# Output products of two token tiles of one expert as a two-by-two block product with seven block products

### What is the reference?

```python
def _moe2_ref(x, w_gate, w_output_gate, w1, w2):      # x 4352 x 512, w1 8 x 512 x 1024, w2 8 x 1024 x 512
    logits = x @ w_gate
    e_idx = np.argmax(logits, axis=1)
    ...
    for e in range(E):
        mask = e_idx == e
        if not mask.any():
            continue
        h = np.maximum(x[mask] @ w1[e], 0.0)
        ye = h @ w2[e]
        out[mask] = gate_w[mask, None] * eom[mask, e, None] * ye
```

### What was edited?

Tiles become pairs of 128-row halves: 256 rows of one expert, each expert's rows padded to a multiple of 256. With the hidden values A (256 x 1024) and `w2` B (1024 x 512) each cut in two by two blocks, the output is made of seven block products of 128 x 512 x 256 (Winograd's form) in place of eight: four matmuls of 256 columns each. VectorE makes four sums of quarters of `w2` for every pair (`t1` to `t4`, 128 x 1024 values each), four sums of hidden quarters (`s1` to `s4`, 128 x 512 each, two of them with the maximum with zero of the fourth quarter in the same instruction), and five sums of products (128 x 256 each), which form the output in SBUF. ScalarE copies two products and applies the maximum with zero to three hidden quarters. The small products take 256 columns. The gate is multiplied into the 32 coefficients before the transpose, not into the output.

```diff
...
-ST = NT + NE - 1
+TS = 2 * P
+LIVE = ROWS // TS
+ST = LIVE + NE - 1
...
-        hT = [a[:, 1024 * q:1024 * (q + 1)].rearrange("p (c t) -> p c t", c=CF) for a in (z3, parts) for q in range(2)]
-        ysb = [z3[:, 2 * W + 512 * q:2 * W + 512 * (q + 1)] for q in range(2)]
+        ysb = [[z3[:, 512 * (2 * q + d):512 * (2 * q + d) + 512] for d in range(2)] for q in range(2)]
...
-        cT = [lgT, extra[:, CD * P:CD * P + P]]
+        cT = extra[:, CD * P:CD * P + TS]
+        c4 = [extra[:, UNIT - TS + P * d:UNIT - TS + P * d + P] for d in range(2)]
...
+        a11, a12, a22, s1, s2, s3, s4 = [half_at[2 * i:2 * i + 2] for i in range(7)]
+        t1, t2, t3, t4 = [[parts[:, 1024 * (4 * q + i):1024 * (4 * q + i) + 1024].rearrange("p (c n) -> p c n", c=4)
+                           for q in range(2)] for i in range(4)]
...
-        pC = [bank[6][:, 0:P], bank[7][:, 0:P]]
-        pY = bank[4:6]
+        pC = bank[6][:, 0:TS]
+        pH = hid[:, :].rearrange("p (k c d t) -> p k c d t", k=2, c=4, d=2)
+        z_a, z_b, z_c = bank[7][:, 0:TS], bank[4][:, 0:TS], bank[5][:, 0:TS]
...
-                                     None, bounds_check=last_out, oob_is_err=False).then_inc(y_out[q % 2], 16)
-
-            def step(t, q, first=False):
-                for d in (0, 1) if q % 2 == 0 else ():
-                    with live_tile(e, live, t + d + 4):
-                        if not isinstance(t, int) or t + d + 4 < ST:
-                            gather(t + d + 4, q + d)
-                scatter(t, q, first and t < 2)
+                e.indirect_dma_start(out, bass.IndirectOffsetOnAxis(ap=rows_to[:, 2 * q + d:2 * q + d + 1], axis=0),
...
+                with live_tile(e, live, t + 1):
+                    if exists(t + 1):
+                        rows_out(t + 1, 1 - q)
+                scatter(t, q, 1)
+                scatter(t, q, 0)
 
             def tile_out(t):
-                e.wait_ge(y_out[t % 2], 16 * (t // 2 + 1))
+                e.wait_ge(y_out[t % 2], 32 * (t // 2 + 1))
 
             for t in range(4):
                 gather_row(t, sidx[:, t:t + 1])
             e.wait_ge(texp_ready, 3)
-            live = e.value_load(texp[0:1, ST:ST + 1], min_val=NT, max_val=ST)
+            live = e.value_load(texp[0:1, ST:ST + 1], min_val=LIVE, max_val=ST)
+            rows_out(0, 0)
...
                 for h in range(2):
                     for g in range(4):
-                        mm = e.matmul(bank[g][:, GW * p + P * h:GW * p + P * h + P],
-                                      gNow[p][32 * g:32 * g + 32, P * h:P * h + P],
-                                      cT[p][32 * g:32 * g + 32, :], start=True, stop=True)
+                        mm = e.matmul(bank[g][:, TS * h:TS * h + TS], gNow[q][32 * g:32 * g + 32, P * h:P * h + P],
+                                      cT[32 * g:32 * g + 32, :], start=True, stop=True)
                 mm.then_inc(hid_psum, 1)
 
-            def output_free(t, at, wait=True):
-                e.wait_ge(relu_a, t + 1)
-                e.wait_ge(relu_v, t + 1)
-                if wait:
-                    e.wait_ge(y_copied, t - 1)
+            def product(to, left, right, add=False):
+                for c in range(4):
+                    mm = e.matmul(to, left[:, c, :], right(c), start=(c == 0 and not add), stop=(c == 3),
+                                  skip_group_check=True)
+                mm.then_inc(prod_psum, 1)
+
+            def step(t, q):
+                at = position(t)
+
+                def kept(k, n):
+                    return lambda c: arena[:, bass.ds(at * UNIT + (4 * k + c) * DM + TS * n, TS)]
+
+                def made(tile):
+                    return lambda c: tile[:, c, :]
+
+                at_least(e, a_ready, t, q, 3, 1)
+                at_least(e, za_copied, t, q, 2, 0)
                 e.wait_ge(v2_ready, at + 1)
-
-            def output(at, q):
-                for c in range(CF):
...
+                product(z_a, a11[q], kept(0, 0))
+                with live_tile(e, live, t + 1):
+                    if exists(t + 1):
+                        turn_c(t + 1, 1 - q)
+                at_least(e, s_ready, t, q, 4, 3)
+                at_least(e, t_ready, t, q, 4, 2)
+                at_least(e, sums, t, q, 5, 0)
+                product(z_b, s2[q], made(t2[q]))
+                at_least(e, t_ready, t, q, 4, 3)
+                product(z_c, s3[q], made(t3[q]))
+                at_least(e, a_ready, t, q, 3, 3)
+                at_least(e, sums, t, q, 5, 1)
+                product(z_a, a12[q], kept(1, 0), add=True)
+                with live_tile(e, live, t + 1):
+                    if exists(t + 1):
+                        hidden(t + 1, 1 - q)
+                product(z_b, s1[q], made(t1[q]))
+                at_least(e, t_ready, t, q, 4, 4)
+                at_least(e, sums, t, q, 5, 2)
+                product(z_c, a22[q], made(t4[q]))
+                at_least(e, s_ready, t, q, 4, 4)
+                at_least(e, sums, t, q, 5, 3)
+                product(z_b, s4[q], kept(1, 1), add=True)
...
+            def copy_c(t, q):
+                at_least(e, c_psum, t, q, 1, 1)
+                at_least(e, hid_psum, t, q, 1, 0)
+                e.activation(cT[:, :], pC, ACT.Copy).then_inc(c_copied, 1)
+
+            def halves(t, q):
+
+                at_least(e, hid_psum, t, q, 1, 1)
+                at_least(e, prod_psum, t, q, 7, -7)
+                for to, k, d in ((a11[q], 0, 0), (a22[q], 1, 1), (a12[q], 1, 0)):
+                    e.activation(to, pH[:, k, :, d, :], ACT.Relu).then_inc(a_ready, 1)
+
+            def first_product(t, q):
+
+                at_least(e, prod_psum, t, q, 7, 1)
+                at_least(e, y_out[q], t, q, 16, -16 * q)
+                e.activation(ysb[q][0][:, TS:DM], z_a, ACT.Copy).then_inc(za_copied, 1)
+
+            def first_quarter(t, q):
+
+                at_least(e, prod_psum, t, q, 7, 4)
+                e.activation(ysb[q][0][:, 0:TS], z_a, ACT.Copy).then_inc(za_copied, 1)
+
+            def step(t, q):
+                first_product(t, q)
+                with live_tile(e, live, t + 1):
+                    if exists(t + 1):
+                        copy_c(t + 1, 1 - q)
+                        halves(t + 1, 1 - q)
+                first_quarter(t, q)
...
-            e.tensor_scalar(cnti[:, :], pT[:, NT * NE:(NT + 1) * NE], float(P - 1), None, ALU.add).then_inc(route, 1)
+            e.tensor_scalar(cnti[:, :], pT[:, NT * NE:(NT + 1) * NE], float(TS - 1), None, ALU.add).then_inc(route, 1)
             e.wait_ge(route, 11)
-            e.tensor_scalar(cnti[:, :], cnti[:, :], 7, 7, ALU.logical_shift_right, ALU.logical_shift_left)\
+            e.tensor_scalar(cnti[:, :], cnti[:, :], 8, 8, ALU.logical_shift_right, ALU.logical_shift_left)\
...
-            e.tensor_scalar(texp[:, ST:ST + 1], row_end[0:1, NE - 1:NE], 1.0 / P, None, ALU.mult)             .then_inc(texp_ready, 1)
+            e.tensor_scalar(texp[:, ST:ST + 1], row_end[0:1, NE - 1:NE], 1.0 / TS, None, ALU.mult)             .then_inc(texp_ready, 1)
...
+                    e.tensor_scalar(c4[d].rearrange("p (g n) -> p g n", g=4),
+                                    row[2 * q + d][:, 0:NS].unsqueeze(1).to_broadcast([P, 4, NS]),
+                                    row[2 * q + d][:, GATE_W:GATE_W + 1], None, ALU.mult).then_inc(c4_ready, 1)
...
+                at_least(e, hid_psum, t, q, 1, -1)
+                e.tensor_copy(gNow[q], gAll[:, bass.ds(ex * GW, GW)]).then_inc(g_copied, 1)
+
+            def quarters(t):
+
+                src = tpos[0:1, t:t + 1] if isinstance(t, int) else tpos[0:1, bass.ds(t, 1)]
+                at = e.value_load(src, min_val=0, max_val=NE - 1)
+                upper_k, lower_k = [arena[:, bass.ds(at * UNIT + UNIT // 2 * k, UNIT // 2)]
+                                    .rearrange("p (c n) -> p c n", c=4) for k in range(2)]
+                return at, upper_k[:, :, 0:TS], upper_k[:, :, TS:DM], lower_k[:, :, 0:TS], lower_k[:, :, TS:DM]
+
+            def right_sum(t, q, k, b):
+
+                at, b11, b12, b21, b22 = b
+                if k == 0:
+                    e.wait_ge(v2_ready, at + 1)
+                    at_least(e, prod_psum, t, q, 7, -7)
+                    e.tensor_tensor(t1[q], b12, b11, ALU.subtract).then_inc(t_ready, 1)
+                elif k == 1:
+                    at_least(e, t_ready, t, q, 4, 1)
+                    e.tensor_tensor(t2[q], b22, t1[q], ALU.subtract).then_inc(t_ready, 1)
+                elif k == 2:
+                    e.tensor_tensor(t3[q], b12, b22, ALU.subtract).then_inc(t_ready, 1)
+                else:
+                    at_least(e, t_ready, t, q, 4, 2)
+                    e.tensor_tensor(t4[q], b21, t2[q], ALU.subtract).then_inc(t_ready, 1)
+
+            def left_sum(t, q, k):
+
+                a21 = pH[:, 0, :, 1, :]
+                if k == 0:
+                    at_least(e, a_ready, t, q, 3, 1)
```

(228 more changed lines are left out.)

29 lines of the change are left out of this document (9 added, 20 removed).

### Where does the old version spend its time?

The page is one execution under the profiler, slowest core; times in us unless marked ns, Lnnn a source line. Parts: engine busy times, 40 slices in busy tenths (PEclk is TensorE's granted clock), DMA queues, the critical chain, the costliest instruction groups (busy, mean ns, idle before and its releaser), DMA issues.

```text
span 454.1 us, 9573 instructions
## 1 busy us (share of the span) xinstructions
PE 420.6 (93%) x3474; PEld 225.8 (50%) x3475; DVE 133.2 (29%) x358; ACT 130.8 (29%) x337; POOL 125.3 (28%) x199
## 2 busy tenths in 40 slices
PE   7889996899898667999999999999999999999994
PEld 6677874663336334444444444444444444444441
DVE  2589998540004931302210221022102201220100
ACT  4899985311001111212121212121212121212110
POOL 3355623041000031232342234223322433243111
PEclk9999999699898888999999999999999999999999
DMA  8999969889999999566773010101010101011100
GB/s 280 369 324 362 386 161 316 324 313 387 436 425 427 423 419 370 206 235 236 229 273 145 25 49 26 48 25 49 26 47 26 49 26 45 26 49 26 48 25 27
DMA packets 31710, 87.27 MB, mean 192 GB/s; under 512 B 6140, under 2 KB 14908, under 8 KB 29628
## 3 DMA queue, kind: packets, MB, share of 16 engines
q1 hardware_dynamic: 27580, 76.66, 45.8%
q0 software_dynamic: 3952, 9.54, 6.2%
q10 hardware_dynamic: 144, 0.59, 0.3%
HBM read 77.27 MB, written 9.78 MB: 192 GB/s over the span
## 4 chain that ended last, share of the span: by engine, by line
PE 79%; DMA 11%; ACT 3%; DVE 2%; issue 2%; SPq 0%; POOL 0%; DVEq 0%; POOLq 0%; ACTq 0%
PE bank L910 54%; DMA parts<-in_moe_w 10%; PE bank L896 4%; PE bank L789 3%; PE bank L577 2%; DMA arena<-in_x 2%; PE bank L840 2%; PE bank L807 2%; PE bank L607 1%; PE bank L640 1%; PE bank L601 1%; PE bank L618 1%; PE bank L590 1%; PE bank L566 1%; PE bank L887 1%
## 5 line engine op out<-in xcount | busy, mean ns | idle before, releaser
L910 PE MATMUL bank<-arena,z 128*128 x288 | 127.5, 595 | 0.0
L910 PE MATMUL bank<-arena,parts 128*128 x272 | 120.4, 595 | 0.0
L910 PEld LDWEIGHTS bank<-arena,z 128*128 128x128 f32 x288 | 53.3, 190 | 61.6 <-issue 60.6
L1091 ACT ACTIVATE z<-bank,gate_to 128x512 f32<-128x512 f32 x35 | 24.1, 687 | 201.7 <-PE bank L910 201.7
L910 PEld LDWEIGHTS bank<-arena,parts 128*128 128x128 f32 x272 | 50.4, 190 | 58.4 <-issue 57.4
L515 POOL DMA_INDIRECT out<-z,rows_to x35 | 35.4, 1012 | 30.3 <-POOL rows_to L512 21.3
L1396 DVE TENSOR_SCALAR z<-bank 128x256 f32<-128x256 f32 x36 | 12.8, 417 | 103.5 <-PE bank L896 103.5
L1396 DVE TENSOR_SCALAR parts<-bank 128x256 f32<-128x256 f32 x34 | 12.1, 417 | 105.4 <-PE bank L896 105.4
L512 POOL CAST rows_to<-gate_to 128x1 int32<-128x1 f32 x35 | 6.4, 183 | 132.2 <-ACT z L1091 132.2
L495 POOL DMA_INDIRECT z<-token_rows,rows_from x32 | 33.6, 1050 | 27.8 <-POOL rows_from L502 24.2
L495 POOL DMA_INDIRECT z<-token_rows,sidx x4 | 4.2, 1061 | 61.6 <-DVE sidx L1373 60.7
(11 more groups left out here) (219 smaller groups left out, 467.9 us busy)
## 6 DMA issues: line engine op xcount, KB each, us to landing
arena<-in_moe_w SPq DMA_DIRECT2D x18, 2048.0 KB, 12.7
arena<-in_moe_w SPq DMA_DIRECT2D x28, 512.0 KB, 8.7
parts<-in_moe_w SPq DMA_DIRECT2D x6, 2048.0 KB, 12.9
arena<-in_x SPq DMA_DIRECT2D x6, 1024.0 KB, 9.5
extra<-in_moe_w SPq DMA_DIRECT2D x4, 512.0 KB, 9.9
arena<-in_x SPq DMA_DIRECT2D x2, 512.0 KB, 5.3
parts<-in_x SPq DMA_DIRECT2D x1, 1024.0 KB, 13.1
token_rows<-z ACTq DMA_DIRECT2D x1, 578.0 KB
```

Of the source, the lines that this page charges most:

```text
L910: mm = e.matmul(pY[q % 2][:, :], hT[q][:, c, :], arena[:, bass.ds(at * UNIT + 512 * c, 512)], start=(c == 0), stop=(c == CF - 1))
L1091: e.activation(ysb[p], pY[p][:, :], ACT.Copy, scale=gate_to[:, q, 0:1])\
```

### How fast was the old version?

| | us |
|---|---|
| median of 3 runs | 455.65 |
| lowest and highest | 451.24, 457.64 |
| the profiled execution's own time | 455.87 |
| its span | 454.1 |
| TensorE matmul busy | 420.6 (93%) |
| VectorE busy | 133.2 (29%) |
| ScalarE busy | 130.8 (29%) |
| GpSimd busy | 125.3 (28%) |

### What happened to the run time?

Run time went down by 2.9%.

The changed kernel takes 441.72 us (median of 4 runs, 439.2 to 443.02) where the kernel before takes 455.14 us (4 runs): a ratio of 0.9706, 95% interval 0.9624 to 0.9788. The profiled execution took 443.02 us, its span is 441.0 us. The experiments further down were timed beside the kernel before at 452.3 us (median of 7 runs, 450.5 to 456.36), and their ratios to it compare fast runs alone, which leaves out one of the four with eight products (466.96 us).

What follows compares the result with a forecast made beforehand. TensorE bounds the output-product stage: 18 pairs of 13.5 us save 23 us, less 11 for waits (5), first pair (5) and last pair (1), so 12 us gained. Forecast 443 us, range 432 to 464.

Steps and rivals of the forecast that it cites:

- the first pair: At the stage's start, the first pair waits for its sums before its second product, about 5 us.
- the last pair: At the stage's end, the last pair's sums and two scatters add about 1 us.
- Products and the small work beside them: TensorE per pair: 56 records take 12.3 us, transposes and small products about 1.2 us, together 13.5 us.
- The way to the other side: On TensorE, 190 ns loads show, records take 0.25 us, 18 pairs 279 us, about 474 us; slower was given 0.19.
- 18 pairs, read from 35 tiles: Output-product stage: 35 tiles make at least 18 pairs, 243 us in place of 266, 23 us less.
- Waits for VectorE: Each pair: last output sums wait for hidden values of the next pair, 0.3 us a pair, 5 us in all.
- VectorE's work: VectorE per pair: sums and copies take about 10.4 us, under TensorE's 13.5, but in a fixed order.

### Why was the prediction right?

The prediction, a gain of 12 us to 443 us on the ground that TensorE sets the stage's pace and does seven products in place of eight, was right in its direction, its size and its main mechanism. The measured time is 441.72 us against 455.14 us. That the sum came so near is in part luck: the first pair cost 3.3 us more than predicted, while the other waits and the last pair cost 2.7 us less, and 2.5 us of the difference between the two profiled executions are not the change's.

The main cause: one block product less for every pair of tiles. With the same pairs and all eight products the kernel took 464.29 us, and a pair 15.29 us; with seven products and the sums of `w2` quarters left out of all but the first two pairs a pair took 13.58 us. The difference, 1.71 us, is the 1.73 us by which products follow each other in the trace. Over 18 pairs it is 30.8 us.

What was paid for it, by the stage of output products, which went from 265.4 to 254.8 us:

| | us |
|---|---|
| pairs of 256 rows: 18 pairs are 36 tiles where 35 were live, and a little more for each | +8.7 |
| seven products in place of eight, 18 x 1.71 | -30.8 |
| waits for VectorE's coefficients in the steady part, 16 x 0.21 | +3.3 |
| first pair | +8.3 |
| sum | -10.5 |
| measured | -10.6 |

Point by point:

- Products and the small work beside them, 13.5 us a pair predicted: 13.58 us measured where the sums of `w2` quarters are left out. The records took 0.216 us (0.22 predicted), so weight loads of 190 ns stay hidden under 256 columns. The way to the other side named in the prediction, records of 0.25 us because the loads show, did not come.
- 18 pairs, read from 35 tiles: 18.
- Waits for VectorE, 0.3 us a pair and 5 us in all predicted: 0.21 us and 3.3 us measured. The size was near, the place was not: the prediction had the output sums wait for hidden values of the next pair, while in the trace TensorE waits for the next pair's coefficients, and in the looped pairs alone. Behind the loop a pair takes 13.58 us with all its sums, so there they hide wholly. With the sums of `w2` quarters and the read of the expert's place, which stands just ahead of the coefficients, left out of the later pairs, the wait was gone. The traces speak for the read: VectorE itself waits 1.29 us for TensorE shortly before, and then 0.89 us pass without work ahead of the coefficients, against 0.17 us with both left out. It was not tested alone.
- VectorE's work, 10.4 us a pair predicted: the rows of the changed kernel give nearly that, 1.22 us for each sum of `w2` quarters, 0.68 to 0.69 us for each hidden sum and 0.42 us for each output sum. But the 0.30 us that the prediction called a sum of 256 elements from SBUF is the row of a copy with one input, and it was scaled fourfold to 1024 elements. That this gives 1.21 us, against 1.22 us measured, is luck.
- The first pair, 5 us predicted: 8.3 us measured. This is the term that was mis-sized. The wait itself is 6.1 us, since the second pair's coefficients also stood behind the sums; what the prediction had not in it is that TensorE, idle for 6 us, then runs at a granted clock of 0.50 from 187.5 to 192 us and takes 5.67 us for 16 records that take 3.7 us later. With VectorE's work for the first pair in another order, and nothing else changed, both went, the first pair took 8.3 us less and the kernel 433.51 us.
- The last pair, 1 us predicted: nothing. From the last product to the end it is 6.5 us before and after.
- Of the 13.1 us between the two spans 2.5 us are not the change's: the stage began at 182.2 us before and at 179.7 us after. With the sums of `w2` quarters left out of the later pairs, where the program is the same up to there, it began at 182.3 us, so this is spread of the part ahead of the stage.

### What carries over to other kernels?

Trading a block product for sums paid here, where TensorE was the only full engine and the sums fitted under its products: about 10 us of VectorE's work a pair bought 1.7 us of TensorE's, and only 0.2 us of that was given back in the steady part, at the coefficients that stand in the same queue. Cost the whole bill: the coarser tiles (8.7 us) and the first pair, whose sums have no product to hide under (8.3 us), took 17.0 of the 30.8 us that the missing products gave. Put what the first products need at the front of VectorE's queue, into the time in which it waits anyway: that alone made the first pair 8.3 us shorter.

### What did the runs show of the hardware?

- VectorE's sums of two tensors in SBUF slow GpSimd's work beside them: issuing a gather took 1409 ns on average and converting the row numbers 736 ns; with the sums of `w2` quarters left out of the later pairs 1036 and 194 ns. None of it was on the path. The Trainium skill ("SBUF — State Buffer", "Who interferes with whom") says that a VectorE instruction with two inputs in SBUF contends with a GpSimd instruction that reads SBUF; the trace agrees for the conversion, by 542 ns. That the gather's 373 ns have the same cause is not shown.
- An idle stretch of TensorE of 6 us, with the granted clock at 0.83 over it, was followed by 4.5 us at 0.50 (1.2 GHz). The wait's own length is then not its whole price: 16 records took 5.67 us in place of 3.7, so about 2 us came on top. With VectorE's order changed there was no such stretch, and the clock stayed at 1.00 (2.4 GHz).
